# Last batch's state softmax moved ahead of the tokens' softmax, and x transposed as two 64-row parts

### What does this kernel compute?

```python
B, H, S, Ns, D = (8, 8, 512, 32, 64)
scores = scale * x @ state^T            # tokens read the states
a = exp(scores - max); a /= a.sum(-1) + 1e-09
xread = a @ state
scores2 = scale * state @ x^T           # states read the tokens
a2 = exp(scores2 - max); a2 /= a2.sum(-1) + 1e-09
sread = a2 @ x
y = concat([xread, sread])              # 8 * (512 + 32) rows of H * D = 512
z = ((y @ w_a) * (y @ w_b)) @ w_out     # d_ff 1536
h = z @ w_in
out = (h - tanh(h)) @ w_out2            # d_ff 2048
```

### What was edited?

The state columns are transposed between the two halves of x's first two batches, through the ring, and are scaled when they are copied, so that no later step scales. Half of the state loads go to SP's queue, and each load of x's second batch waits for the same quarter of the first. x is transposed as two parts of 64 rows by 64-column identities, alternating between two banks. DVE's maximum of the states gives the negated value at once. ACT copies the states' softmax before it takes the tokens' exponential. In the last round only the states' softmax is done; the tokens' softmax of the last batch and the exponential of the one before it go to rounds 1 to 6 of the tail block. POOL rounds the first weight chunk and splits one more chunk of the output weights earlier.

```diff
-            return banks[((6, 2)[k] if k < 2 else (4, 6)[k % 2]) + e]
+            return banks[((1, 6)[k] if k < 2 else (4, 6)[k % 2]) + e]
...
@@ sync: loads
+                    if i == 1:
+                        sp.wait_ge(x_loaded[0][u], 16)
...
             load_x(1)
+            for b in range(B // 2, B):
+                load_state(b)
...
@@ gpsimd
-            for i in range(1, B + 1):
+            for i in range(1, B - 1):
                 normalise(i - 1)
                 if i + 2 < B:
                     unstage(i + 2)
-                if i in (5, 7):
-                    split_wo((i - 5) // 2)
-            for k in range(2, F1 // 2):
+                if i > 4:
+                    split_wo(i - 5)
+            pool.wait_ge(wab_loaded[0], 32)
+            pool.wait_ge(sread_mm, 2 * (B - 1))
+            pool.tensor_copy(wch[0][:, :, :, :], wab[:, 0, :, :, 0:P]).then_inc(wc_high, 1)
+            split_wo(2)
+            for i in range(B - 2, B):
+                normalise(i)
+            for k in range(3, F1 // 2):
                 split_wo(k)
@@ tensor
-            def x_transposes(i):
-                for u in range(KC):
-                    pe.wait_ge(x_ready, KC * i + u + 1)
-                    ring_wait(("x", i, u))
-                    for c in range(QC):
-                        mm = pe.transpose(bank_of(("x", i, u))[:, c * P:(c + 1) * P],
-                                          x_sb[i % 3][:, c, 2 * u:2 * u + 2, :].rearrange("p h d -> p (h d)"), ident[:, :])
-                    mm.then_inc(ring_mm, 1)
+            def x_transposes(i, m):
+                pe.wait_ge(x_ready, KC * i + 2 * m + 2)
+                for r in range(2):
+                    ring_wait(("x", i, 2 * m + r))
+                for k in range(2 * QC):
+                    u, c = 2 * m + k // QC, k % QC
+                    for r in range(2):
+                        rows = slice(r * D, (r + 1) * D)
+                        mm = pe.transpose(bank_of(("x", i, 2 * m + r))[:, k * D:(k + 1) * D],
+                                          x_sb[i % 3][rows, c, 2 * u:2 * u + 2, :].rearrange("p h d -> p (h d)"),
+                                          ident[rows, rows])
+                        if k == 2 * QC - 1:
+                            mm.then_inc(ring_mm, 1)
...
-            for grp in range(2):
-                state_transposes(grp)
             for i in range(B + 1):
                 if i < B:
-                    x_transposes(i)
+                    x_transposes(i, 0)
+                    if i < 2:
+                        state_transposes(i)
+                    x_transposes(i, 1)
+                if 0 < i < B:
+                    score_transposes(i - 1)
                 if i > 1:
                     read_transpose(i - 2)
-                if i > 0:
-                    score_transposes(i - 1)
-                if i > 1:
+                if 1 < i < B:
                     a1_transposes(i - 2)
+                if i == B:
...
+                    state_products(0)
                 if i > 0:
                     a2_transposes(i - 1)
...
-            state_products(0)
             state_products(1)
             read_transpose(B - 1)
...
                     if idx == 0 and f == 1:
-                        pe.wait_ge(sw_low, 2)
+                        pe.wait_ge(sw_low, 4)
+                        score_transposes(B - 1)
+                    if idx == 0 and f == 4:
+                        pe.wait_ge(shifted, 2 * B)
+                        a1_transposes(B - 2)
+                    if idx == 0 and f == 6:
...
                         a1_transposes(B - 1)
@@ scalar
-                act.copy(stt[:, :, grp * P:(grp + 1) * P], st_ps[grp][:, :].rearrange("p (u m) -> p u m", u=KC)).then_inc(stt_copied, 1)
+                act.mul(stt[:, :, grp * P:(grp + 1) * P],
+                        bank_of(("t", grp))[:, :].rearrange("p (u m) -> p u m", u=KC), SCALE).then_inc(stt_copied, 1)
...
                 if i > 0:
-                    exp_tokens(i - 1)
                     copy_a2(i - 1)
-                if i < B:
-                    copy_scores(i)
+                    if i < B - 1:
+                        exp_tokens(i - 1)
+                copy_scores(i)
+            exp_states(B - 1, 0)
+            exp_states(B - 1, 1)
+            copy_reads(B - 2)
+            copy_a2(B - 1)
...
-            round_w(0)
-            copy_reads(B - 1)
             for e in range(2):
                 round_sw(0, e)
+            copy_reads(B - 1)
...
-                    if idx == 0 and f == 1:
-                        copy_a1(B - 1)
+                    if idx == 0 and f in (1, 2):
+                        exp_tokens(B - 3 + f)
+                    if idx == 0 and f in (4, 6):
+                        copy_a1(B - 4 + f // 2)
@@ vector
-                    dve.reduce_max(max2[:, e:e + 1], st[:, e, :], AX_X).then_inc(max2_done, 1)
-                    dve.wait_ge(max2_done, 2 * i + e + 1)
-                    dve.tensor_scalar(bias2[:, e:e + 1], max2[:, e:e + 1], -SCALE, None, ALU.mult).then_inc(bias2_ready, 1)
+                    dve.tensor_reduce(bias2[:, e:e + 1], st[:, e, :], AX_X, ALU.max, negate=True).then_inc(bias2_ready, 1)
...
             w_remainder(0)
+            scale_reads(B - 1)
             read_remainder(B - 1)
...
                     if idx == 0 and f == 1:
-                        copy_a1(B - 1)
+                        shift_tokens(B - 1)
+                    if idx == 0 and f in (2, 3):
+                        invert_tokens(B - 4 + f)
+                    if idx == 0 and f in (4, 6):
+                        copy_a1(B - 4 + f // 2)
```

More of the change, by code:

```diff
@@ L75, in build @@
         s_loaded = [sem(f"s_loaded_{g}") for g in range(2)]
-        stt_mm, stt_copied = sem("stt_mm"), sem("stt_copied")
+        stt_copied = sem("stt_copied")
         x_loaded, x_ready = [[sem(f"x_loaded_{r}_{u}") for u in range(KC)] for r in range(2)], sem("x_ready")
@@ L80, in build @@
         st_mm, st_copied = sem("st_mm"), sem("st_copied")
-        max2_done, bias2_ready, exp2_done = sem("max2_done"), sem("bias2_ready"), sem("exp2_done")
+        bias2_ready, exp2_done = sem("bias2_ready"), sem("exp2_done")
         eps2_done, inv2_ready = sem("eps2_done"), sem("inv2_ready")
@@ L172, in build @@
         max1, sum1, eps1, inv1 = (sb(attn, n, [P, QC * H]) for n in ("max1", "sum1", "eps1", "inv1"))
-        max2, bias2, sum2, eps2, inv2 = (sb(attn, n, [P, 2]) for n in ("max2", "bias2", "sum2", "eps2", "inv2"))
+        bias2, sum2, eps2, inv2 = (sb(attn, n, [P, 2]) for n in ("bias2", "sum2", "eps2", "inv2"))
         attn.close()
@@ L220, in build @@
                 for u in range(KC):
+                    if u == 2 and i < 2:
+                        note(("t", i), stt_copied, i + 1)
                     note(("x", i, u), xt_copied, KC * i + u + 1)
-            if i > 0:
+            if 0 < i < B:
                 for half in range(2):
                     note(("s", i - 1, half), shifted, 2 * (i - 1) + half + 1)
-            if i > 1:
+            if 1 < i < B:
                 note(("a1", i - 2, 0), at_dve, i - 1)
@@ L230, in build @@
                     note(("a2", i - 1, half), a2t_copied, 2 * (i - 1) + half + 1)
+        late = [(name, j, half) for name, j in (("s", B - 1), ("a1", B - 2), ("a1", B - 1)) for half in range(2)]
         def ring_count(key):
-            return place[key] + 1
+            return 1 + (place[key] if key in place else len(free_after) + late.index(key))
         def bank_of(key):
             return ring[place[key] % 5] if key in place else sw_ps[key[2]]
-        RING_USES = len(free_after)
-        def last_a1(q):
-            return RING_USES + q + 1
         block = outer.enter_context(nc.Block())
@@ L247, in _, with load_state @@
         def _(sp):
+            def load_state(b):
+                rows = slice((b % 4) * NS, (b % 4 + 1) * NS)
+                sp.dma_start(sn[rows, b // 4, :].rearrange("n (h d) -> n h d", h=H),
+                             state_v[b, :, :, :]).then_inc(s_loaded[b // 4], 16)
             def load_x(i):
                 for u in range(KC):
-                    if i > 1:
+                    if i == 1:
+                        sp.wait_ge(x_loaded[0][u], 16)
+                    elif i > 1:
                         sp.wait_ge(x_ready, KC * (i - 2) + u + 1)
@@ L283, in _ @@
                     load_wab(i - 5)
[L285 to L290, removed]
+            load_wo(2)
+            load_wo(3)
+            load_wab(4)
+            load_wab(5)
+            store_at(B - 2)
+            load_wo(4)
+            store_at(B - 1)
+            load_wo(5)
             def load_at(blk):
@@ L423, in state_transposes @@
                 pe.wait_ge(s_loaded[grp], 64)
+                ring_wait(("t", grp))
                 for u in range(KC):
-                    mm = pe.transpose(st_ps[grp][:, u * P:(u + 1) * P], sn[:, grp, u * P:(u + 1) * P], ident[:, :])
-                mm.then_inc(stt_mm, 1)
```

(103 more changed lines are left out.)

### What did one profiled run look like?

One profiled execution on the slowest core, in us unless ns is written; L12 is line 12 of the kernel. 1 busy time (PEld: TensorE's weight loads), 2 busy tenths in 40 slices (PEclk: granted clock), 3 DMA queues, 4 the chain that ended last, 5 costly groups with the idle time before them and its releaser, 6 DMA issues.

```text
span 1469.0 us, 20369 instructions
## 1 busy us (share of the span) xinstructions
PE 1432.2 (97%) x7840; PEld 1159.6 (79%) x7840; DVE 779.9 (53%) x1273; ACT 593.2 (40%) x1116; POOL 93.0 (6%) x78
## 2 busy tenths in 40 slices
PE   5789999999999999999999999999999999999998
PEld 4679777777777777777788888888888888888887
DVE  4875343434343433333575656566665665656565
ACT  5853232323232323233454444344444444444443
POOL 3533000000101000013000000000000000000000
PEclk9999999999999999999999999999999999999999
DMA  6551001001010201011120101010010101001000
GB/s 208 195 178 54 29 12 33 29 16 42 31 61 13 72 1 72 1 58 44 58 73 14 44 1 57 0 57 0 0 57 0 57 0 47 10 0 43 0 29 15
DMA packets 36865, 62.77 MB, mean 43 GB/s; under 512 B 4288, under 2 KB 27840, under 8 KB 33728
## 3 DMA queue, kind: packets, MB, share of 16 engines
q1 hardware_dynamic: 34432, 61.09, 12.4%
q10 hardware_dynamic: 2368, 0.79, 0.2%
HBM read 39.85 MB, written 22.02 MB: 42 GB/s over the span
## 4 chain that ended last, share of the span: by engine, by line
PE 91%; DVE 1%; ACT 1%; issue 0%; DVEq 0%; ACTq 0%
PE bank L25 30%; PE bank L26 29%; PE bank L27 29%; PE bank L508 3%; DVE wcl L949 0%; DVE neg L1019 0%; DVE g L1021 0%; DVE neg L1011 0%; ACT third L825 0%; ACT h L824 0%; DVE mask L1013 0%; DVE gl L1005 0%; ACT gh L820 0%; DVE abl L965 0%; ACT wch L761 0%
## 5 line engine op out<-in xcount | busy, mean ns | idle before, releaser
L820 ACT CAST gh<-g 128x512 fp32r<-128x512 f32 (+1 forms) x144 | 86.0, 597 | 311.0 <-DVE g L1021 311.0
L963 DVE TENSOR_TENSOR ab<-ab,bank 128x512 f32<-128x512 f32 (+1 forms) x108 | 71.0, 658 | 251.8 <-PE bank L27 234.5
L1011 DVE SCALAR_TENSOR_TENSOR neg<-third,h 128x512 f32<-128x512 f32 (+1 forms) x144 | 95.5, 663 | 150.4 <-ACT third L825 150.3
L25 PE MATMUL bank<-abh,wo 128*128 128x512 f32 (+1 forms) x432 | 165.7, 384 | 0.1
L26 PE MATMUL bank<-abl,wo 128*128 128x512 f32 (+1 forms) x432 | 163.2, 378 | 0.0
L27 PE MATMUL bank<-abh,wo 128*128 128x512 f32 (+1 forms) x432 | 162.9, 377 | 0.0
L25 PE MATMUL bank<-ath,swh 128*128 128x512 f32 x384 | 149.4, 389 | 0.0
L26 PE MATMUL bank<-atl,swh 128*128 128x512 f32 x384 | 149.4, 389 | 0.0
L27 PE MATMUL bank<-ath,swl 128*128 128x512 f32 x384 | 149.4, 389 | 0.0
L1005 DVE TENSOR_TENSOR gl<-g,gh 128x512 fp32r<-128x512 f32 (+1 forms) x144 | 95.4, 662 | 91.4 <-ACT gh L820 91.4
L775 ACT COPY ab<-bank 128x512 f32<-128x512 f32 (+1 forms) x108 | 60.8, 563 | 205.4 <-PE bank L27 185.5
(11 more groups left out here) (115 smaller groups left out, 2938.3 us busy)
## 6 DMA issues: line engine op xcount, KB each, us to landing
x_stage<-in_x_dram SPq DMA_DIRECT2D x32, 256.0 KB, 5.4
x_d<-y SPq DMA_DIRECT2D x8, 1024.0 KB, 5.1
x_raw<-x_d SPq DMA_DIRECT2D x8, 1024.0 KB, 6.3
out_dram<-y SPq DMA_DIRECT2D x8, 1024.0 KB, 4.6
at_d<-at SPq DMA_DIRECT2D x8, 512.0 KB, 3.5
at_raw<-at_d SPq DMA_DIRECT2D x8, 512.0 KB, 5.8
stage<-in_moe_w_in_dram SPq DMA_DIRECT2D x16, 256.0 KB, 4.3
stage<-in_moe_w_out_dram SPq DMA_DIRECT2D x16, 256.0 KB, 4.6
```

Of the source, the lines that this page charges most:

```text
L25: pe.matmul(out, w_hi, m_hi, start=first, stop=False)
L820: act.copy(gh[(f - 1) % 3][:, 0:n], g[(f - 1) % 2][:, 0:n]).then_inc(g_high, 1)
L963: dve.tensor_tensor(ab[:, 0:n], ab[:, 0:n], hidden_bank(idx, f, 1)[:, 0:n], ALU.mult).then_inc(ab_done, 1)
L1011: dve.scalar_tensor_tensor(out=neg[s][:, 0:n], in0=third[s][:, 0:n], scalar=1.0, in1=h[s][:, 0:n], op0=ALU.subtract, op1=ALU.mult).then_in ...
```

### How long did it take before?

| | |
|---|---|
| median of 3 runs | 1471.52 us (1471.37 to 1472.22) |
| the profiled execution's own time | 1471.18 us |
| its span in the profile | 1469.0 us |
| PE busy | 1432.2 us (97%) |
| PEld busy | 1159.6 us (79%) |
| DVE busy | 779.9 us (53%) |
| ACT busy | 593.2 us (40%) |
| POOL busy | 93.0 us (6%) |

### What did the forecast say?

The attention stage, about 92 us, was taken to go at the pace of DVE and its hand-overs with ACT, everything behind it bound by PE. Savings of 2 + 3 + 1.5 us, 6.5 off 1471.5, gave 1465 us, range 1460 to 1469.

### Faster or slower?

Change in run time: -0.63%.

The changed kernel takes 1461.93 us (median of 4 runs, 1460.69 to 1464.53) against 1471.44 us before: 9.5 us less, a ratio of 0.9937 with a 95% interval of 0.9920 to 0.9955. The profiled execution took 1462.53 us; its span is 1460.7 us, 8.3 us shorter than the one before.

A forecast was written before the change was run, and what follows sets the result against it.

The forecast's parts named there:

- The start: Ahead of the first scores, PE idles 10.6 us for states; two load queues and x transposes needing no states save 2 us.
- The loop: Attention rounds: bias scalings and their hand-overs leave DVE, states' softmax copied earlier; 0.4 us per batch over seven, about 3 us.
- PE is not the limit there, so little of it counts: Attention loop: x transposes, 17.4 us in all, may halve, but little of that saving shortens the kernel.
- DVE as the pace of the loop: Attention loop: DVE, busy 8.74 us of 10 against PE's 8.10, sets the pace together with the hand-overs with ACT.
- The order named: Attention loop: copying the states' softmax before the tokens' exponential counts toward the 0.4 us saved per batch.
- The end: Last scores to first product: 3 to 4 us earlier, 2 us given back in the tail block, net 1.5 us.
- DVE in the tail block: Tail block: DVE, busy 7.80 of 10, takes 7 us more over three rounds of some 4.3 us, just fitting.
- The rival: 64-row x transposes run one after the other, double to 35 us, DVE late in tail: 1477 us; slower has chance 0.05.

### Why was the prediction right, and where its sum was not?

The main cause of the measured gain of 9.5 us is the start. In the traces 6.3 of the 8.3 us between the two spans stand there: the first product of the scores comes at 10.7 us in place of 17.0. With the start alone in the kernel before, the time fell by 3.9 us in the median and by 6.3 us between the spans of the profiled executions. The second cause is a pair of orders in the loop (ACT copies the states' softmax ahead of the tokens' exponential, PE transposes the scores ahead of the reads), 4.2 us when made alone; in the changed kernel most of that is eaten by the 64-row transposes, which cost 2.6 us (with whole blocks put back the kernel takes 1459.3 us). The third is the end, 2.7 us net in the traces and 1.0 us, not told apart from none, when put back.

- **The whole.** Forecast was 1465 us, 6.5 us off, as 2 for the start, 3 for the loop and 1.5 for the end. Direction and range held. In the traces the start gave 6.3 us, the loop lost 0.6 and the end gave 2.7. That the sum came near is luck in part: the start gave 4.3 us more than was said and the loop 3.6 us less.
- **The start, forecast at 2 us, is the term that was mis-sized most.** It measured 6.3 us. PE waited not for the first group of states (7.2 us) only: the second group, landed at 11.7 us, stood ahead of x in PE's order, though x's first quarter was in place at 4.8 us and its last at 8.4. In the changed kernel PE transposes x at 6.26 us. The forecast named that x's first transposes need no states, but did not set the time at which x was in place against the 12.6 us at which PE came to it. The change has two parts here, the order and the loads by two queues, and no run parts them; but the data for the first scores came no sooner than before, which speaks for the order.
- **The loop, forecast at 3 us of DVE and hand-over time, saved what was said and gave it back.** Where nothing disturbs it, a round takes 7.63 us in place of 8.50. But the step "PE is not the limit there, so little of it counts" took the 64-row transposes to be harmless, and that failed. They are 128 more matmuls and 128 more weight loads in all, and PE then stood four times, 6.1 us in sum, with no semaphore to wait for. Two of the stops, of 1.07 and 1.05 us, cost their rounds nothing (7.63 and 7.64 us); the two of 1.82 and 2.19 us made rounds of 9.69 and 10.15 us. With whole blocks the seven rounds take 54.6 us in place of 59.0, and 58.4 in the kernel before. With most of x left out of the loads of its last five batches, and the 64-row transposes kept, the stops fall to 1.9 us and the kernel takes 1459.1 us. The stops are refills of PE's instruction stream: they stand 256 or 257 instructions apart, and each ends 1.3 to 1.5 us behind the end of a packet of 16 KB on the instruction queue. That the refills are late because of the x loads beside them is argued from the two runs and not shown. The Trainium skill (Runtime: NRT & Kernel Launch, Instruction fetch mechanics) says that the stream comes in 16 KiB blocks of 256 instructions and that the cost of crossing from one to the next is mostly hidden. The packets and the count agree with it here; that the cost is hidden holds with whole blocks, where no stop is seen, and not with the 64-row transposes, with stops of 1.05 to 2.19 us.
- **DVE as the pace of the loop.** The two scalings of the bias in each round were named first, and they are the smaller part: with both orders changed and the scalings kept, a round takes 7.82 us, so 0.7 of the 0.9 us are the orders' and at most about 0.2 are left for the scalings, which were not taken out alone. The order named, ACT's copies ahead of the tokens' exponential, does nothing alone (1472.8 us). It needs PE's score transposes ahead of the reads, which the forecast did not name.
- **The end.** Forecast was a first product 3 to 4 us earlier and 2 us given back; the traces show 6.2 us earlier and 3.45 us given back. From the copies of the last scores to the last states' transposes, the stretch that the forecast had in view, it is 2.5 us. Another 1.4 come ahead of it, since the copies end sooner behind the last scores (2.3 us in place of 3.7), and 2.3 behind it, where half of the products of states and weights now stand ahead of those transposes. Before, 16 of the transposes that have left this stretch ran at a granted clock of 0.50 for most of their time (1.91 and 1.75 us for eight, in place of 1.04), and no run tells what that is worth. In the tail block PE is busy 2.7 us more, 2.1 of them in the 16 transposes, and idle 0.8 us more, for DVE's remainders.
- **DVE in the tail block.** The forecast said that 7 us of new work in three rounds of 4.3 us "just fits" with DVE busy 7.80 of 10. By these numbers it does not: they leave 2.8 us. The work measured 6.9 us (40.98 us busy in place of 34.06), as forecast, and it came through because it is spread over rounds 1 to 6 and not over three, and because DVE was busy only 63% of the whole tail block before.
- **The rival.** Doubling of the transposes to 35 us did not come: they fell from 17.4 to 12.3 us. 32 parts take 1.22 us where 16 whole blocks take 1.97, which speaks for parts that run side by side, two at a time; no view shows it directly. The harm came another way.

What stays open is how much of the start survives in the median execution: undone in the changed kernel it cost 3.1 us, added to the kernel before it gave 3.9, and the trace of each shows 5.7 to 6.3 us at the start itself. The parts measured in runs of their own (3.9 for the start, 4.2 for the orders, 2.6 lost to the 64-row transposes, 1.0 for the end) come to 6.5 us of the 9.5, so the share of each in the median is not settled.

### What carries over to other kernels?

An idle engine at the start is priced by what else was ready while it waited, not by how much sooner the awaited data can land: here the first quarter of x had been in place for some 7 us while PE stood for states that it did not yet need. A loop that goes through several engines may not move when one engine's order is mended, since the wait goes to the next queue; look for the instruction that stands behind the new wait, and change both. Splitting an operation on an engine into more and smaller instructions can cost more than its busy time saves: here 5.1 us less of transposes made the kernel 2.6 us slower. Compare the engine's idle time that no semaphore explains before and after.

### What did the runs show of the hardware?

Two things were not expected. The first are the stops of PE without a semaphore. In the four kernels that show them there are 13, of 0.45 to 3.09 us; all stand at one of four places, 256 or 257 of PE's instructions apart, and each ends 1.3 to 1.6 us behind the end of a packet of 16 KB on the instruction queue. The second is what can come behind a stop: after 1.82 us of standing, PE's granted clock is 0.50, its lower level of 1.2 GHz, for the stretch in which eight transposes take 1.97 us in place of 1.09, and again after the stop of 2.19 us; it is back at 1.00 later. Windows of the changed kernel:

```profile
38.95:42.30 3.35, 3.35 (x27) 3.23 (x24) 1.79 (x4) 3.35 (x9) 2.88 (x5) 0.50 0.91 271
49.20:52.50 3.30, 3.30 (x24) 3.18 (x21) 1.74 (x3) 3.30 (x9) 2.38 (x5) 0.50 0.99 325
52.70:69.00 16.30, 13.82 (x281) 10.34 (x280) 14.21 (x31) 14.57 (x31) 10.75 (x10) 1.00 0.18 70
```

After the stops of 1.05 and 1.07 us it stayed at 1.00. The length of a stop alone does not decide it: with the last batch's token softmax put back ahead of the tail block PE stopped for 2.26 us, and the clock stayed at 1.00. The two rounds of 9.69 and 10.15 us lose 4.6 us on the undisturbed 7.63, more than their stops of 1.82 and 2.19 us alone.
